# Routing operands of the later phases in PSUM, first tokens rounded tile by tile, and some zero matmuls as fp32r

## The edit

It does three things. The small operands of the routing's phases after the first get places in the PSUM bank that the routing uses (`later`), while the first phase keeps its SBUF operands (`first`); some instructions are fused, one is split in two, and most steps from `take` on come one step later. The first expert's tokens are turned so that tiles 0 and 1 have a bank each and are rounded as wholes, and only the last tile is rounded part by part. Of the zero matmuls in the recurrence's first steps, 8 of bf16 with 512 columns become 4 and 5 of fp32r with 512 and 384 columns, on a new tile of zeros.

```diff
+        zeros = sb("zeros", [P, 512], F32R)
...
+            pool.memset(zeros[:].bitcast(F32), 0.0).then_inc(wide_zeroed, 1)
             quick.set_up(pool)
...
+            def fill_wide(count, cols):
+                for n in range(count):
+                    pe.matmul(ps_y_cols[:, 0:cols], zeros[:, 0:P], zeros[:, 0:cols], start=True, stop=True)
...
-                fill(FILL[j])
+                if j == 0:
+                    pe.wait_ge(wide_zeroed, 1)
+                    fill_wide(4, 512)
+                    fill_wide(5, CAP)
+                else:
+                    fill(FILL[j])
...
-QUICK_LINKS = 53
+QUICK_LINKS = 48
...
+Operands = namedtuple("Operands", "best is_over got room_now newly_full rank past past_next at_col cols_past row")
...
-    STEPS_A_PHASE = TAKE + 7
+    STEPS_A_PHASE = TAKE + 8
...
+        self.first = Operands(self.best, is_over, got, room_now, newly_full, rank, past[:, :, 0:T3], past[:, :, T3:2 * T3], at_col,
+                              cols_past, row)
...
+        at = [96]
+        def words(count):
+            at[0] += count
+            return bank[:, at[0] - count:at[0]]
+        self.free, self.place_of, self.number = (words(TILES) for _ in range(3))
+        self.slot_best, self.slot_number = (words(SLOTS) for _ in range(2))
+        self.open_cap, room_now, newly_full = (words(E) for _ in range(3))
+        self.fine_step = words(FINE_ROUNDS)
+        shared = words(TILES * E)
+        got = shared.rearrange("p (t e) -> p t e", t=TILES)
+        past_next, at_col = (shared[:, n * TILES * T3:(n + 1) * TILES * T3].rearrange("p (t c) -> p t c", t=TILES)
+                             for n in range(2))
+        best, self.low_apart, self.expert_numbers = (words(count) for count in (TILES, 1, E))
+        self.later = Operands(best, self.free, got, room_now, newly_full, self.free, self.first.past, past_next, at_col,
+                              self.first.cols_past, self.number)
...
+    def operands(self, p):
+        return self.first if isinstance(p, int) else self.later
...
-            link(dve.tensor_copy(self.expert_numbers, self.numbers[:, 1:E + 1]))
-            link(dve.tensor_copy(self.best_of, self.best[:]))
...
-            link(dve.tensor_tensor(self.room[:], self.room[:], self.ps_room, ALU.subtract))
-            link(dve.tensor_scalar(self.full_now[:], self.room[:], 0.5, None, ALU.is_lt))
-            link(dve.tensor_tensor(self.newly_full[:], self.full_now[:], self.full_before[:], ALU.subtract))
+            link(dve.tensor_tensor(o.room_now[:, :], self.room[:], self.ps_room, ALU.subtract))
+            link(dve.scalar_tensor_tensor(out=o.newly_full[:, :], in0=o.room_now[:, :], scalar=0.5,
+                                          in1=self.full_before[:], op0=ALU.is_lt, op1=ALU.subtract))
...
+    def tell_order(self, dve, p, o):
+        self.link(dve, dve.tensor_tensor(self.expert_part[:], o.newly_full[:, :], self.tiles[:, 0:E], ALU.mult))
+            dve.tensor_reduce(self.order[:, bass.ds(p, 1)], self.expert_part[:], AX_X,
+                              ALU.max).then_inc(self.order_ready, 1)
...
+    def take(self, dve, p):
+        link = lambda ins: self.link(dve, ins)
+        o = self.operands(p)
+        te = [P, TILES, E]
+        link(dve.tensor_scalar(o.is_over[:, :], o.best[:, :], self.base[:, 0:1], None, ALU.is_ge))
+        link(dve.tensor_tensor(o.got[:, :, :], self.choice[:], o.is_over[:, :].unsqueeze(2).broadcast_to(te), ALU.mult))
+        if o is self.later:
+            self.assign(dve, o)
+            dve.tensor_reduce(self.got_rows[:], o.got[:, :, :].rearrange("p t e -> p e t"), AX_X,
+                              ALU.add).then_inc(self.got_ready, 1)
+        if o is self.first:
+            self.assign(dve, o)
+    def assign(self, dve, o):
+        self.link(dve, dve.scalar_tensor_tensor(out=self.free_cap[:], in0=o.is_over[:, :], scalar=-2.0 * BIG,
+                                                in1=self.free_cap[:], op0=ALU.mult, op1=ALU.add))
+        self.link(dve, dve.tensor_tensor(self.assigned[:], self.assigned[:], o.got[:, :, :], ALU.add))
...
-                pe.wait_ge(self.at_row_ready, 2 * p + i + 1)
+                pe.wait_ge(self.at_row_ready, 2 * p + (i + 1 if self.operands(p) is self.first else 2))
...
+        last_turned = (ps_acc[T3 - 1], ps_up[1][0], ps_up[1][1])
...
+                for t in range(T3 - 1):
+                    act.wait_ge(first_turned, t + 1)
+                    act.copy(by_tile(x_high, t), by_k(ps_acc[t])).then_inc(first_high_ready, 1)
+                for k in range(K1):
+                    act.wait_ge(x_turned, k + 1)
+                    act.copy(by_tile(x_high, T3 - 1)[:, k, :], last_turned[k][:, 0:P]).then_inc(x_high_ready, 1)
...
+                for t in range(T3 - 1):
+                    dve.wait_ge(first_high_ready, t + 1)
+                    dve.tensor_tensor(by_tile(x_low, t), by_k(ps_acc[t]), by_tile(x_high, t).bitcast(F32), ALU.subtract)
+                for k in range(K1):
+                    dve.wait_ge(x_high_ready, k + 1)
+                    dve.tensor_tensor(by_tile(x_low, T3 - 1)[:, k, :], last_turned[k][:, 0:P],
+                                      by_tile(x_high, T3 - 1)[:, k, :].bitcast(F32),
+                                      ALU.subtract).then_inc(x_low_ready, 1)
...
-                        tr = pe.transpose(ps_acc[k][:, t * P:(t + 1) * P], x_tok[:, t, k * P:(k + 1) * P], idt[:, :])
+                        into = by_k(ps_acc[t])[:, k, :] if t < T3 - 1 else last_turned[k][:, 0:P]
+                        tr = pe.transpose(into, x_tok[:, t, k * P:(k + 1) * P], idt[:, :])
```

More of the change, by code:

```diff
@@ L622, in __init__ @@
         self.cut_full = sb("cut_full", [FINE_CUTS - 1, 1], BF16)
-        self.is_over = sb("is_over", [P, TILES])
-        self.got = sb("got", te, BF16)
+        is_over = sb("is_over", [P, TILES])
+        got = sb("got", te, BF16)
         self.got_rows = sb("got_rows", [P, E], BF16)
         self.assigned = sb("assigned", te, BF16)
-        self.full_now = sb("full_now", [P, E])
+        room_now = sb("room_now", [P, E])
         self.full_before = sb("full_before", [P, E])
-        self.newly_full = sb("newly_full", [P, E])
+        newly_full = sb("newly_full", [P, E])
         self.filled = sb("filled", [P, PHASES + 1])
-        self.expert = sb("expert", [P, 1])
         self.expert_part = sb("expert_part", [P, E])
@@ L635, in __init__ @@
         self.before = sb("before", [P, TILES])
[L636 to L640, removed]
+        rank = sb("rank", [P, TILES])
+        past = sb("past", [P, TILES, 2 * T3])
+        at_col = sb("at_col", [P, TILES, T3])
+        cols_past = sb("cols_past", [P, TILES])
+        row = sb("row", [P, TILES], BF16)
         self.token_parts = sb("token_parts", [P, TILES, T3, 2], BF16)
         self.still_free = sb("still_free", [P, TILES], BF16)
+        self.first = Operands(self.best, is_over, got, room_now, newly_full, rank, past[:, :, 0:T3], past[:, :, T3:2 * T3], at_col,
+                              cols_past, row)
         self.odd = sb("odd", [P, 3])
@@ L691, in use @@
         self.bank = bank
[L694 to L699, removed]
+        at = [96]
[10 more added lines that the diff above has]
+                             for n in range(2))
+        assert at[0] > CAP
+        best, self.low_apart, self.expert_numbers = (words(count) for count in (TILES, 1, E))
+        self.later = Operands(best, self.free, got, room_now, newly_full, self.free, self.first.past, past_next, at_col,
+                              self.first.cols_past, self.number)
     def load(self, sp, consts):
@@ L841, in vector_step @@
         if s == 1:
-            for of, into in ((self.best_of, self.slot_best), (self.number, self.slot_number)):
+            for of, into in ((o.best, self.slot_best), (self.number, self.slot_number)):
                 link(dve.tensor_tensor(self.held_part, self.held, of.unsqueeze(1).broadcast_to(by_slot), ALU.mult))
@@ L854, in vector_step @@
         if s == take:
-            self.take(dve, self.is_over_apart)
-        if s == take + 1:
+            self.take(dve, p)
+        if s == take + 2:
             dve.wait_ge(self.got_summed, p + 1)
-            link(dve.tensor_tensor(self.room[:], self.room[:], self.ps_room, ALU.subtract))
-            link(dve.tensor_scalar(self.full_now[:], self.room[:], 0.5, None, ALU.is_lt))
-            link(dve.tensor_tensor(self.newly_full[:], self.full_now[:], self.full_before[:], ALU.subtract))
[L862 to L866, removed]
-            dve.tensor_reduce(self.mine[:], self.marks[:], AX_X, ALU.max).then_inc(self.mine_ready, 1)
[L868 to L872, removed]
+            link(dve.tensor_tensor(o.room_now[:, :], self.room[:], self.ps_room, ALU.subtract))
+            link(dve.scalar_tensor_tensor(out=o.newly_full[:, :], in0=o.room_now[:, :], scalar=0.5,
+                                          in1=self.full_before[:], op0=ALU.is_lt, op1=ALU.subtract))
```

(79 more changed lines are left out.)

41 lines of the change are left out of this document (20 added, 21 removed).

## The program it belongs to

```python
def _attn_ref(q, k, v, alpha):            # B, H, S, D = 4, 8, 768, 48
    for t in range(S):
        state = alpha[:, :, t, :, None] * state + np.einsum('bhd,bhe->bhde', k[:, :, t], v[:, :, t])
        y[:, :, t] = np.einsum('bhd,bhde->bhe', q[:, :, t], state)

def _moe_ref(x, w_gate, w1, w2):          # N, D, E, F = 3072, 384, 8, 1024
    cap = N // E                          # 384 tokens for each expert
    logits = x @ w_gate
    order = np.argsort(-logits.flatten())
    for idx in order:                     # greedy: the largest logit first
        tok, e = int(idx) // E, int(idx) % E
        if assigned[tok] >= 0 or counts[e] >= cap:
            continue
        assigned[tok] = e
        counts[e] += 1
    for e in range(E):
        mask = assigned == e
        out[mask] = np.maximum(x[mask] @ w1[e], 0.0) @ w2[e]

def _moe2_ref(x, w_gate, w_val, w_out):   # d_ff = 1536
    g = x @ w_gate
    return (g * (1.0 / (1.0 + np.exp(-g))) * (x @ w_val)) @ w_out

out = _moe2_ref(_moe_ref(rows of _attn_ref(q, k, v, alpha)))
```

## Baseline

| | |
|---|---|
| time, median of 3 | 866.2 us (866.18 to 866.59) |
| profiled execution, its own time | 865.13 us |
| span of its profile | 863.3 us |
| PE busy | 824.6 us (96%) |
| DVE busy | 536.3 us (62%) |
| ACT busy | 299.0 us (35%) |
| POOL busy | 247.4 us (29%) |
| mean granted TensorE clock | 0.976 |
| PE's longest wait after 165 us: for DVE's `u_low` | 8.7 us |

### Its profile

How to read it: one execution, slowest core, us unless ns; L and a number is a source line. 1 busy time by engine, 2 the same in 40 slices (tenths; PEclk the granted TensorE clock), 3 DMA queues, 4 the chain that set the end, 5 groups by cost and what they waited for, 6 DMA issues and landing times.

```text
span 863.3 us, 16838 instructions
## 1 busy us (share of the span) xinstructions
PE 824.6 (96%) x6115; PEld 785.4 (91%) x6115; DVE 536.3 (62%) x1127; ACT 299.0 (35%) x605; POOL 247.4 (29%) x263
## 2 busy tenths in 40 slices
PE   9999992995999999999999999999999999999995
PEld 5888982795999999999999999999999999999995
DVE  9999977748745674567456645764576457642332
ACT  2566652330333333333333333333233332333221
POOL 3222210385824041404140514050405040504001
PEclk9999995897999999999999999999999999999998
DMA  8898843301210121022102210220022002200000
GB/s 288 287 318 285 299 149 96 125 1 51 77 49 28 54 85 36 26 65 80 37 18 70 78 34 18 73 82 28 18 73 82 27 18 73 82 27 19 1 1 32
DMA packets 25858, 70.98 MB, mean 82 GB/s; under 512 B 3808, under 2 KB 10464, under 8 KB 25824
## 3 DMA queue, kind: packets, MB, share of 16 engines
q1 hardware_dynamic: 19296, 56.39, 19.9%
q0 software_dynamic: 3072, 9.44, 3.4%
q10 hardware_dynamic: 3456, 4.72, 1.5%
HBM read 61.10 MB, written 9.44 MB: 82 GB/s over the span
## 4 chain that ended last, share of the span: by engine, by line
PE 77%; DVE 4%; issue 1%; ACT 1%; DMA 0%; POOL 0%; POOLq 0%; ACTq 0%; DVEq 0%
PE ps_up L1702 47%; PE ps_acc L1702 28%; DVE quick_free_cap L927 1%; PE ps_turn_again L959 1%; PE ps_turn_again L979 1%; PE ps_turn L1708 1%; DVE z_low L1658 1%; ACT z_high L1600 0%; DVE quick_at_row L896 0%; PE ps_turn_again L815 0%; DMA x_tok<-x_rows,slot_token 0%; DVE quick_at_row L784 0%; PE ps_up L1708 0%; POOL x_tok L1561 0%; DVE ps_up L1667 0%
## 5 line engine op out<-in xcount | busy, mean ns | idle before, releaser
L1506 POOL TENSOR_TENSOR w_low<-w_raw,w_high 128x384 fp32r<-128x384 f32 x120 | 127.7, 1090 | 247.1 <-ACT w_high L1587 246.8
L1702 PE MATMUL ps_up<-z_high,gated_high 128*128 128x384 f32 x576 | 197.0, 342 | 1.4 <-DVE z_low L1658 1.4
L1702 PE MATMUL ps_up<-z_low,gated_high 128*128 128x384 f32 x576 | 194.9, 338 | 0.0
L1702 PE MATMUL ps_up<-z_high,gated_low 128*128 128x384 f32 x576 | 194.2, 337 | 0.0
L1606 ACT CAST u_high<-ps_up 128x384 fp32r<-128x384 f32 x96 | 46.0, 479 | 203.8 <-DVE ps_up L1667 203.8
L1702 PEld LDWEIGHTS ps_up<-z_high,gated_high 128*128 128x128 f32 x576 | 108.7, 189 | 3.0 <-issue 2.0
L1702 PEld LDWEIGHTS ps_up<-z_high,gated_low 128*128 128x128 f32 x576 | 108.3, 188 | 0.0
L1702 PEld LDWEIGHTS ps_up<-z_low,gated_high 128*128 128x128 f32 x576 | 108.2, 188 | 0.0
L1702 PE MATMUL ps_acc<-gated_high,u_high 128*128 128x384 f32 x288 | 98.8, 343 | 9.0 <-DVE u_low L1670 9.0
L1663 DVE TENSOR_TENSOR act_out<-ps_up,act_out 128x384 f32<-128x384 f32 x96 | 53.4, 557 | 80.8 <-ACT act_out L1603 72.7
L1702 PE MATMUL ps_acc<-gated_high,u_low 128*128 128x384 f32 x288 | 98.0, 340 | 0.0
(11 more groups left out here) (196 smaller groups left out, 1452.9 us busy)
## 6 DMA issues: line engine op xcount, KB each, us to landing
w_raw<-in_experts SPq DMA_DIRECT2D x64, 384.0 KB, 3.1
qka_in<-in_qka SPq DMA_DIRECT2D x22, 770.5 KB, 6.0
gated_raw<-in_gated SPq DMA_DIRECT2D x12, 576.0 KB, 6.0
v_in<-in_v SPq DMA_DIRECT2D x24, 192.0 KB, 5.1
x_rows<-y_rows ACTq DMA_DIRECT2D x24, 192.0 KB, 3.7
qka_in<-in_qka SPq DMA_DIRECT2D x2, 512.0 KB, 4.8
qka_in<-in_qka SPq DMA_DIRECT2D x2, 258.5 KB, 3.6
out<-o_tok,to_rows POOLq DMA_INDIRECT x24
```

Source lines behind the costliest of these rows:

```text
L1506: part = pool.tensor_tensor(w.low[:, m % RING, cols], w.raw[:, m % RING, cols], w.high[:, m % RING, cols].bitcast(F32), ALU.subtract)
L1702: mm = pe.matmul(acc, lhs[a], rhs[b], start=(first and i == 0), stop=(last and i == 2))
```

## Expected

The prediction took the first expert's stall to lie wholly on the path, TensorE being nearly always busy afterwards. Terms of -10.3, -0.3, -0.1, 0 and 0 gave 866.2 - 10.7 = 855.5 us, range 853.8 to 857.2.

## Timing with the edit

The kernel now needs 1.4% less time.

The changed kernel takes 853.78 us (median of 4, 853.43 to 855.08), against 866.19 us (865.51 to 866.59) for the kernel before on the same chip: a ratio of 0.986, 95% interval 0.9843 to 0.9877, or 12.4 us less. The profiled execution of the changed kernel took 853.57 us with a span of 851.7 us, 11.6 us less than the span before. Its mean granted TensorE clock is 0.982 (0.976 before).

What follows compares the result with a forecast made beforehand.

Steps and rivals of the forecast that it cites:

- The stall: First expert: TensorE idles 8.69 us behind the held `free_cap` update, then runs at halved pace; removing this counted as -10.3 us.
- work with two SBUF operands: First expert: vector instructions with two SBUF operands are held until GpSimd's row of instructions ends; `free_cap` update 10.14 us.
- The shorter chain of vector instructions before the first expert: Before the first expert: some small vector instructions fused and one split, estimated at -0.3 us.
- The rounding by tiles: First expert's tokens: saves at most TensorE's 1.10 us wait; zero matmuls hold all transposes until shortly before, so -0.1 us.
- The fp32r zero matmuls: Zero matmuls: they replace others of about the same length, so 0 us.
- Order and token lists one step later: Routing: order and token lists come one step later and still in time, so 0 us.
- the small terms: Terms besides the stall: vector chain -0.3 us, tile rounding -0.1, fp32r zeros 0, order and token lists 0.

## Review

### Why the prediction was right

The main cause is the one forecast. In the first expert GpSimd subtracts without a pause for 26 us, and in the kernel before a vector instruction of 128x24 elements whose operands lay in SBUF took 10.14 us instead of 0.18, because it was held until that run ended; TensorE then idled 8.69 us and ran on for nine products at 1.2 GHz. With the operand in PSUM the instruction takes 0.18 us. With the operand that had moved (`is_over`) put back to SBUF and all else as changed, it took 10.73 us and the kernel 864.75 us, against 853.8 to 854.0 for the changed kernel on two other chips and 855.3 on the same chip with the routing's operands alone changed.

Point by point:

- The stall was priced at 10.3 us from the start of the last product ahead of it to the end of the slow products. The first expert became shorter by 10.71 us in the profiled executions, and with the routing's part alone by 10.66 us (247.1 - 161.15 against 257.75 - 161.14): right, though 0.3 to 0.4 us too small, and nothing was given back later.
- The reading of what is held, "work with two SBUF operands", was right for the instruction in question and too narrow as a rule. A copy of 128x24 with a single SBUF source was held for 10.72 us and a TENSOR_SCALAR of 128x8 for 7.06, while a TENSOR_REDUCE from SBUF (0.50 us) and a copy of one element a lane (0.14) passed. A bf16 TENSOR_TENSOR of 128x192 with both inputs in SBUF was held for 10.28 us. It did no harm here: in the changed kernel every vector instruction under the run has an operand in PSUM except three `TENSOR_REDUCE` kinds. The prediction had said that all of them have one, but these three pass unheld (0.16 to 0.34 us). The Trainium skill's page "SBUF — State Buffer", section "Who interferes with whom", states this list: copies and TENSOR_SCALAR can contend with GpSimd, TENSOR_TENSOR does with both inputs in SBUF, TENSOR_REDUCE never does on trn2. These traces agree on all four.
- The shorter chain of vector instructions before the first expert was put at -0.3 us. With the routing's part alone the first product started at 161.15 us, against 161.14: nothing of it arrived. The first gather was issued 0.2 us earlier, but its issue took 0.2 us longer, and the third went out at 156.39 us as before (156.40).
- The rounding by tiles was put at -0.1 us, since all three tiles were thought to reach the vector engine at once. This step failed. It overlooked that TensorE waits for the third tile's rows (0.33 us before, 0.49 after), so that tiles 0 and 1 can be rounded meanwhile. With the rounding alone the first product started at 160.83 us and the kernel took 865.10 us against 866.27; in the changed kernel it starts at 160.50 us. By these starts the term was too small by 0.2 to 0.5 us; the medians give 1.1, but their interval doesn't tell the gain from nothing.
- The fp32r zero matmuls were put at 0. Alone they gave 865.87 us against 866.27, with an interval of the ratio that reaches to both sides of 1.
- Order and token lists one step later were put at 0. In the changed kernel TensorE waits for neither after the first phase.
- The total was forecast at 10.7 us and came to 12.4, at the very edge of the range (853.78 us, with a low end of 853.8). That the time came out at the edge and not beyond it is partly luck: the small terms erred in both directions, and the changed kernel's executions spread over 1.6 us. In the profiled executions the gain was 11.6 us. The profiled execution of the kernel before was 1.1 us shorter than its median and that of the changed kernel 0.2 us, which accounts for the other 0.8. Of the 11.6 us, 0.5 lie in the seven later experts (85.27 us each before, 85.20 after), where no wait of TensorE explains them; they stay open.

### What to carry to other kernels

Where GpSimd works from SBUF in a long unbroken run, look in the vector engine's timeline for a tiny instruction with a length that ends where the run ends; give it a source in PSUM, and all others up to the run's end too, for with one instruction freed the hold moved to the next and the time stayed at 866 us. A `TENSOR_REDUCE` could stay in SBUF. With GpSimd's run broken up by waits the hold took about 1 us, but GpSimd's own work came later: here that left 2.3 us of the gain. Look at the reverse as well: vector work from SBUF lengthened GpSimd's issue of gathers from about 1 to 1.95 us, and moving it elsewhere, with fewer zero matmuls, gave a further 1.6 us by the medians, 1.1 of it seen in the trace.

### What the runs showed of the hardware

**The hold has two lengths.** In six traced executions, of six kernels, a held instruction waited through up to eleven GpSimd instructions of 0.97 us, although each of them ended and the next began in between, and although GpSimd met waits, already satisfied, among them. The profiled execution of the kernel before with the fp32r zeros alone took 858.69 us, and in it the same instructions were held only until the GpSimd instruction under way had ended (timeline of DVE):

```profile
194.86 0.54 DVE L939 SCALAR_TENSOR_TENSOR quick_free_cap<-quick_is_over,quick_free_cap 128x24 f32<-128x24 f32 x1
195.43 1.02 DVE L941 TENSOR_TENSOR quick_assigned<-quick_assigned,quick_got 128x192 bf16<-128x192 bf16 x1
...
199.36 0.92 DVE L872 TENSOR_SCALAR quick_full_now<-quick_room 128x8 f32<-128x8 f32 x1
```

under a run of 27 as in the others:

```profile
178.82 26.25 POOL L1376 TENSOR_TENSOR gated_low<-gated_raw,gated_high 128x384 fp32r<-128x384 f32 x27
```

On that chip the unaltered kernel before had 4 of 28 executions at 858.4 to 860.2 us with the rest at 864.9 to 868.4, and on another none of 29 below 865.1. I take the four to be this, but only the one execution of the other kernel was traced under an unbroken run. Against such an execution the change would be worth about 5 us (858.69 against 853.78), not 12. The short form stands also in the trace with GpSimd's run broken up, where a hold of 0.95 us ended with the first of three GpSimd instructions that ran back to back. What decides between the two stayed open. The Trainium skill's page "SBUF — State Buffer", section "SBUF: two separate sides", says that of GpSimd and a vector instruction with two SBUF inputs the one that starts first has the shared pair "for the whole instruction", and that the other is blocked. The short form agrees with it, the hold of 10.73 us over eleven instructions does not, and the measurement decides.

**An issue of an indirect DMA from GpSimd took 1.95 us** under vector TENSOR_TENSOR instructions with SBUF operands (1.74 us in the kernel before), and 1.17 us with them moved away; the second went from 1.22 to 0.96 us.

**The clock can fall in the short idle time before the first expert.** In one profiled execution of the changed kernel the granted clock was 1.00 from 155 to 161 us. In the last four of these microseconds TensorE had been busy for 0.60, 0.55, 0.34 and 0.45 us, and the clock then was 0.51 and 0.50, the lower of its two levels (1.2 GHz), until 164 us. In the other execution it was 1.00 from 157 us and stayed there. The first of these took 854.69 us and its first expert 87.45 us; the other took 853.57 and 85.90 us. The row of the slower one in a table of windows (columns as above):

```profile
161.00:162.00 1.00, 1.00 (x5) 1.00 (x5) 0.01 (x1) 0.93 (x1) 0.00 (x0) 0.51 0.81 264
```

Differences of up to about 1.5 us between two single profiles of these kernels should therefore not be read as an effect of a change.
